# The diagonal kept in a bf16 copy of A, and low parts on GpSimd in another order

## What was changed

The diagonal is added to nf (GpSimd, L444) before n_b is copied from it, and the copy stands behind that of x_b. The first mask keeps the diagonal; the first level's products then start their banks afresh, and the 16 products that wrote the turned seed to P_XT are gone. The low part of the sixth h chunk (and its high part on ScalarE) moves from the first x2 chunk to the step "rv", one slot earlier; GpSimd's rl_b moves from "r" to "yt", behind a portion of the experts; the first unit's input is cut at the end of loop 1; the last six cuts of w_in2 and the first chunks of the output weights stand in other slots.

```diff
-        CUT_AT += [(2, i) for i in (0, 1, 1, 2, 3, 3, 4, 5, 5, 6, 7, 8)]
+        CUT_AT += [(2, i) for i in (0, 1, 1, 2, 3, 4, 5, 6, 7, 8, 9, 10)]
...
+        def unit_of(g):
+
+            return (g - 1) // 2 - 1 if g % 2 and g >= 3 else None
...
-                    if (g, i) == (2, 0):
-                        run("xs", 0, 0)
...
                     for piece, at in enumerate(CUT_AT):
                         if at == (g, i):
                             run("cut", 0, piece)
+                    if (g, i) == (1, 14):
+                        run("xs", 0, 0)
...
-        NC_FIRST, NC_ALL, NZERO = 11, 45, 2
+        NC_FIRST, NC_ALL, NZERO = 11, 46, 2
...
-                if (kind, g, x) == ("h", 0, (4, 0)):
+                if (kind, g, x) == ("h", 0, (5, 0)):
                     sp.wait_ge(lo_cut, len(PIECES))
                     for n in range(WS):
                         load_chunk(n)
...
                     halves(m)
+                    if n == LEVELS[0]:
+
+                        done(pool.tensor_tensor(m[:, :], m[:, :], eye_b[:, :], ALU.add))
...
                 if kind == "n":
-                    pool.wait_ge(n_ok, g + 1)
+                    pool.wait_ge(e_n, g + 1)
                     pool.tensor_tensor(nf[:, :, :], nf[:, :, :], wide(eye), ALU.add).then_inc(a_ok, 1)
-                if kind == "r":
+                if kind == "yt":
                     pool.wait_ge(rf_ok, g + 1)
                     pool.tensor_tensor(rl_b[:, :, :], rf[:, :, :], t_b[:, :, :], ALU.subtract).then_inc(rl_ok, 1)
...
-                if (kind, g, x) == ("h", 0, (5, 2)):
+                if (kind, g) == ("rv", 3):
                     for n in range(WS):
                         low_chunk(n)
                 if kind == "h" and x[1] == 0 and x[0] > 0:
                     low_h(g, x[0] - 1)
-                if kind == "x2" and x[0] == 0:
+                if kind == "rv" and unit_of(g) is not None:
+                    low_h(unit_of(g), M1 - 1)
+                if (kind, g, x[0] if kind == "x2" else 0) == ("x2", UNITS - 1, 0):
                     low_h(g, M1 - 1)
...
                     tiles(P_X, xt_b, eyes(eye_b), start="first").then_inc(p_x, 1)
-                    tiles(P_XT, eyes(eye_b), xt_b, start="first")
...
                     if k < NL - 1:
-                        tiles(P_X, xt_b, t_b, start="none").then_inc(p_x, 1)
-                    tiles(P_XT, t_b, xt_b, start="none").then_inc(p_xt, 1)
+                        tiles(P_X, xt_b, t_b, start="none" if k else "first").then_inc(p_x, 1)
+                    tiles(P_XT, t_b, xt_b, start="none" if k else "first").then_inc(p_xt, 1)
...
-                if kind == "n":
-                    act.wait_ge(e_n, g + 1)
-                    copy(n_b[:, :, :], nf[:, :, :]).then_inc(n_ok, 1)
                 if kind == "seed":
                     act.wait_ge(p_x, NX * g + 1)
                     copy(x_b[:, :, :], pt(P_X)).then_inc(e_x, 1)
+                    act.wait_ge(a_ok, g + 1)
+                    copy(n_b[:, :, :], nf[:, :, :]).then_inc(n_ok, 1)
...
+                if kind == "rv" and unit_of(g) is not None:
+                    high_h(unit_of(g), M1 - 1)
+                if (kind, g) == ("rv", 3):
+                    for n in range(WS):
+                        high_chunk(n)
...
-                    if (u, m) == (0, 5):
-                        for n in range(WS):
-                            high_chunk(n)
...
-                    if m == 0:
+                    if (u, m) == (UNITS - 1, 0):
                         high_h(u, M1 - 1)
...
                     if g == 0:
-                        dve.wait_ge(s_const, NC_FIRST + 6 * (x + 1))
+                        dve.wait_ge(s_const, NC_FIRST + 6 * (x + 1) + 1)
```

## The program it belongs to

```python
for t in range(S):                                   # state: (B, H, 40, 40)
    y[:, :, t] = einsum('bhd,bhde->bhe', r_t, state)
    Sa = einsum('bhde,bhe->bhd', state, a_t)
    state = state * w_t[:, :, None, :] - einsum('bhd,bhe->bhde', Sa, b_t) + einsum('bhd,bhe->bhde', v_t, k_t)
x = y.transpose(0, 2, 1, 3).reshape(B * S, H * D)    # (3072, 320)
h = max(x @ w1, x @ w2, x @ w3)                      # d_ff 768
x = h @ w_out
h = x @ w_in                                         # d_ff 2048
out = (h * tanh(softplus(h))) @ w_out2
```

## Where the time went without the edit

| | |
|---|---|
| median of 3 runs | 1195.17 us (1194.83 to 1197.04) |
| the profiled execution: time, span | 1199.68 us, 1198.0 us |
| mean granted TensorE clock | 0.98 of full speed |
| busy share: TensorE, VectorE, ScalarE, GpSimd | 95%, 46%, 51%, 52% |
| chain of waits that ended last, share of the span | TensorE 85%, VectorE 6%, GpSimd 4%, ScalarE 2%, issue 2%, DMA 1% |
| TensorE busy in 0 to 40 us | 28.70 us, mean granted clock 0.70 |
| TensorE busy in 97 to 149 us | 43.13 of 52 us |
| TensorE busy in 200 to 1150 us | 933.83 of 950 us |

### Profiler output for the unedited kernel

One profiled execution on the slowest core, in us unless ns is written; L12 is line 12 of the kernel. 1 busy time (PEld: TensorE's weight loads), 2 busy tenths in 40 slices (PEclk: granted clock), 3 DMA queues, 4 the chain that ended last, 5 costly groups with the idle time before them and its releaser, 6 DMA issues.

```text
span 1198.0 us, 50439 instructions
## 1 busy us (share of the span) xinstructions
PE 1140.5 (95%) x22388; PEld 1071.2 (89%) x22388; DVE 555.7 (46%) x962; ACT 611.7 (51%) x1492; POOL 624.4 (52%) x703
## 2 busy tenths in 40 slices
PE   6777899999999999999999999999999999999998
PEld 6667899999999999998999899999999999999897
DVE  5664534634544544553553463464454454453120
ACT  2544565356456355455545436535645545545534
POOL 6543756357257246446356435625725734634746
PEclk7788999999999999999999999999999999999999
DMA  5434434133242333333332314413323233311212
GB/s 149 131 94 121 115 105 115 42 103 104 57 112 80 85 96 86 93 89 81 100 91 76 97 51 110 116 44 103 93 67 108 80 89 94 84 53 50 82 52 67
DMA packets 111065, 106.79 MB, mean 89 GB/s; under 512 B 51713, under 2 KB 93953, under 8 KB 110849
## 3 DMA queue, kind: packets, MB, share of 16 engines
q1 hardware_dynamic: 110848, 103.56, 31.2%
HBM read 95.65 MB, written 3.93 MB: 83 GB/s over the span
## 4 chain that ended last, share of the span: by engine, by line
PE 85%; DVE 6%; POOL 4%; issue 2%; ACT 2%; DMA 1%; SPq 0%; DVEq 0%; ACTq 0%; POOLq 0%
PE bank L617 34%; PE bank L485 19%; PE bank L665 14%; PE bank L502 3%; PE bank L644 3%; PE bank L509 3%; PE bank L525 2%; PE bank L591 2%; PE bank L563 2%; DVE t_b L866 2%; POOL x_b L447 1%; PE bank L515 1%; POOL hl L468 1%; DVE rvu L888 1%; DMA room<-wi 1%
## 5 line engine op out<-in xcount | busy, mean ns | idle before, releaser
L472 POOL TENSOR_TENSOR wl<-room,wh 128x320 fp32r<-128x320 f32 x264 | 232.2, 883 | 35.3 <-ACT wh L695 32.3
L462 POOL TENSOR_TENSOR gl<-room,gh 128x256 fp32r<-128x256 f32 x192 | 147.6, 771 | 132.4 <-ACT room L792 131.6
L866 DVE TENSOR_TENSOR t_b<-bank,level 128x512 bf16<-128x512 f32 x120 | 82.6, 688 | 240.3 <-PE bank L485 240.2
L695 ACT ACTIVATE wh<-room 128x320 fp32r<-128x320 f32 x264 | 123.9, 470 | 117.5 <-PE bank L665 47.4
L468 POOL TENSOR_TENSOR hl<-room,hh 128x256 fp32r<-128x256 f32 x72 | 66.0, 917 | 213.6 <-ACT hh L695 213.6
L695 ACT ACTIVATE x_b<-bank 128x512 bf16<-128x512 f32 x120 | 71.7, 598 | 147.8 <-PE bank L485 147.1
L792 ACT ACTIVATE gh<-bank 128x256 fp32r<-128x256 f32 x192 | 73.8, 384 | 101.0 <-PE bank L617 100.3
L617 PE MATMUL bank<-x_hi,w_hi 128*128 128x256 f32 x648 | 119.2, 292 | 5.3 <-issue 3.9
L665 PE MATMUL bank<-wh,gh 128*128 128x320 f32 x384 | 121.9, 317 | 0.0
L931 DVE TENSOR_TENSOR room<-bank,room 128x256 f32<-128x256 f32 x144 | 60.9, 423 | 125.7 <-PE bank L617 112.7
L665 PE MATMUL bank<-wl,gh 128*128 128x320 f32 x384 | 118.3, 308 | 0.0
(11 more groups left out here) (124 smaller groups left out, 2670.7 us busy)
## 6 DMA issues: line engine op xcount, KB each, us to landing
room<-wo SPq DMA_DIRECT2D x264, 160.0 KB, 2.3
st<-bk SPq DMA_DIRECT2D x24, 512.0 KB, 4.8
dec<-wdec SPq DMA_DIRECT2D x24, 260.0 KB, 3.6
ak<-a_in SPq DMA_DIRECT2D x48, 128.0 KB, 4.3
r<-rv_in SPq DMA_DIRECT2D x24, 256.0 KB, 2.7
v<-rv_in SPq DMA_DIRECT2D x24, 256.0 KB, 3.1
tv<-vt_in SPq DMA_DIRECT2D x48, 80.0 KB, 2.7
vu<-vt_in SPq DMA_DIRECT2D x48, 80.0 KB, 2.6
```

Source lines behind the costliest of these rows:

```text
L462: pool.tensor_tensor(gl[:, n % M2 % GT, :], gr[:, n % GR, :], gh[:, n % M2 % GT, :], ALU.subtract).then_inc(gl_ok, 1)
L472: pool.tensor_tensor(wl[:, n % WS, :], wr[:, n % WR, :], wh[:, n % WS, :], ALU.subtract).then_inc(wl_ok, 1)
L695: return nc.scalar.activation(o, i, ACT.Copy, scale=scale)
L866: nc.vector.tensor_tensor(t_b[:, :, :], pt(P_T), wide(level_mask[x]), ALU.mult).then_inc(e_t, 1)
```

## Forecast, written ahead of the run

TensorE was taken to bind from 200 us and to starve before 150 us. Minus 4.5, 7.5, 3 and 1.5, plus 8 for the start, sum to minus 8.5 us: 1186.5 us, 8 in 10 between 1180 and 1194.

## On the chip

New time over old: 0.9862, so faster.

The changed kernel takes 1179.39 us (median of 4 runs, 1178.81 to 1181.68); the kernel before took 1196.11 us beside it (median of 4). The ratio is 0.9862, 95% interval 0.9841 to 0.9883: 16.7 us less.

The account below looks back on a forecast made before the run.

Parts of the forecast that it names:

- The start, plus 8 us: At the start, n_b waits for the diagonal added behind all constants; first level's product near 21.5 us, not 13.45: plus 8.
- The order on GpSimd, minus 7.5 us: Ahead of the fourth x2 chunk: hl a slot earlier and rl_b behind three wl end the wait for wl: minus 7.5.
- minus 3 for the input's cut: At the first h: input cut a slot earlier removes a 3.9 us wait, at a little cost on VectorE: minus 3.
- minus 1.5 for the weight cuts: Last weight cuts: spreading them over more slots saves time: minus 1.5 us.
- The turned seed, minus 4.5 us: In each step: 16 seed products of 0.25 us go, 24 times; half of the steps lose the gain to n_b's copy: minus 4.5.
- The other side, 1203 us: All 24 steps: n_b 0.5 us late beyond the seed's gain, start costs 10 us: some 1203 us; slower by over 0.2%: 0.09.

## Afterwards

### Why the prediction was wrong

The forecast was 1186.5 us, faster, with a range of 1180 to 1194; the kernel took 1179.39. The direction was right, and so was the sign of every term; the gain came out at 16.7 us and not 8.5, because the two largest gains were priced by the waits as the profile lists them, and that was too little. The main cause of the gain is the order of low parts on GpSimd, 8.8 us in nine loops; next comes loop 2 (from the first product of step 3 to that of step 4) with 7.5 us. The turned seed gives some 3, loop 3 and the end 1.8, and 5.5 us of the start's loss are left at step 3: 15.6 us in all, as far as the two profiled executions lie apart without three waits of the one before that name no releaser.

- **The start, plus 8 us: right.** The bf16 copy n_b waits for the diagonal, which GpSimd adds only after all constants; the first level's product moved from 13.45 to 21.83 us and step 1 from 37.13 to 45.09. With that one addition moved ahead, the kernel took 1170.45 us and its span 1168.9 instead of 1177.1.
- **The order on GpSimd, minus 7.5 us: too small.** The mechanism was as told: rl_b (the residual's low part) and hl (that of the sixth h chunk) ran ahead of the three wl (low parts of output weights) for which TensorE waits at the fourth chunk of the second layer's products, x2. The size was read from the listed waits, 7.7 us in 10. With the old order put back alone, each of the nine loops between steps 5 and 22 that have this chunk took 0.98 us longer, 8.8 us in all, and the kernel 1188.80 us; in loop 2, the tenth, nothing was lost. Moving hl is worth 0.7 of the 0.98, as rl_b alone in its old place brought back 0.28.
- **Loop 2, minus 3 for the input's cut and minus 1.5 for the weight cuts: this step failed.** The loop went from 53.93 to 46.43 us, minus 7.5. The forecast took the 3.9 us in which the first h product (first expert layer) waits for its input, less a little for VectorE, and left out the clock behind the wait. In the kernel before, the 24 products behind that wait took 4.53 us where the changed kernel, at a granted clock of 1.00, needs 3.02: wait and clock are 5.4 us. With the input's cut put back alone TensorE waited 3.02 us and ran these products in 5.39 us at 0.50, and the loop took 52.66. The place to which the cut went cost nothing to be seen: loop 1 took 27.71 us with it and without it. For the weight cuts, the kernel before waits 1.42 and 0.72 us in this loop for x_b on ScalarE, which stands behind cuts whose data have not landed; the changed kernel doesn't. With the weight cuts put back alone it waited 1.25 and 1.83 us, ran the next portion in 5.2 us at 0.54, and the loop took 50.54.
- **The turned seed, minus 4.5 us with half of the steps losing the gain: too large, if by little.** By its own words it is 3: half of 24 times 0.25. Loops of even number keep about 0.25 us. In those of odd number some 0.15 to 0.2 stay: between steps 10 and 11 TensorE is 0.25 us ahead behind the seed and 0.17 behind the first level's product, which starts at 432.88 us, as n_b's copy on ScalarE, just ahead of it, ends at 432.82. From step 5 to 23 the kernel with n_b, mask and seed as before needed some 4 us more, but its start was 8.3 us shorter, and it took 1177.74 us: that part alone is no gain.
- **Loops 0 and 1 (steps 1 to 3), nothing forecast.** The lag behind the kernel before fell from 7.96 us at step 1 to 5.51 at step 3. Waits for zt, a ScalarE copy that no longer stands behind that of n_b, fell from 1.8 us to 0.2 and may be a part of it. It can't be told from variation: in kernels alike there, step 1 began at 43.10 to 45.09 us, the loop from step 1 to 2 took 27.6 to 30.7, and step 3 began at 99.41 to 103.20.
- **The other side, 1203 us with n_b late in every step, didn't come.** Its terms add up to some 1205. TensorE waits for n_b twice in the whole span, 9.5 us of it at the start.

### What to carry to other kernels

A wait that lasts a few microseconds on a busy TensorE is to be priced with the work behind it at the granted clock that the trace shows after such waits: here a wait of 3.0 us cost 5.4, as the 24 products behind it took 2.4 us longer. When a value gets a new producer, look where the first one stands in that producer's order: an addition of 1.27 us cost 8 us once, since it was queued behind constants that it doesn't need. And on an engine that works in order, what stands ahead of the part that is waited for is worth moving even where the engine is idle half of the time.

### What the runs showed that was not expected

The profiled execution before had waits of TensorE in front of plain products, with no semaphore that had come late. The largest, in its timeline:

```profile
682.08 0.25 PE L485 MATMUL bank<-x_b,n_b 64*64 64x64 bf16 x4 [1.77 <-issue]
```

and the windows around it:

```profile
676.00:680.00 4.00, 4.00 (x113) 3.87 (x116) 0.85 (x2) 1.94 (x5) 1.30 (x1) 1.00 0.84 261
680.00:682.10 2.10, 0.33 (x26) 0.22 (x22) 0.00 (x0) 1.38 (x4) 0.49 (x1) 1.00 0.03 7
682.10:684.00 1.90, 1.90 (x13) 1.86 (x14) 0.69 (x1) 0.00 (x0) 0.23 (x1) 0.60 0.03 9
684.00:686.00 2.00, 2.00 (x11) 2.00 (x11) 0.01 (x1) 0.38 (x1) 0.00 (x0) 0.53 0.00 0
```

TensorE was fully busy up to 680 us, idle for 1.77, and then had a granted clock of 0.60 and 0.53 for some 4 us; behind the wait of 0.93 us, at 397.88, it stayed at 1.00. The loop with the wait of 1.77 took 47.79 us where its like took 44.27. Such waits are in every profile, at other places and mostly below 1 us; what causes them stays open. Each of the three came within 2 us after some 4 us in which the DMA engines were busy 0.70 or more, but so are stretches in other loops without such a wait; that instructions, which the page of the profile lists among what DMA moves (178 packets on one queue), came late is a rival that no run here tests. Two single executions can differ by some microseconds for them, so a sum over a whole span is less safe than the lengths of loops that repeat.
